# Routing a batch beside attention: one small operation a step, and a new order of the work behind it

**Profiler page.** One profiled execution on the slowest core, in us unless ns is written; L12 is line 12 of the kernel. 1 busy time (PEld: TensorE's weight loads), 2 busy tenths in 40 slices (PEclk: granted clock), 3 DMA queues, 4 the chain that ended last, 5 costly groups with the idle time before them and its releaser, 6 DMA issues.

```text
span 960.8 us, 16616 instructions
## 1 busy us (share of the span) xinstructions
PE 918.4 (96%) x5115; PEld 759.3 (79%) x5116; DVE 448.7 (47%) x866; ACT 364.0 (38%) x795; POOL 506.0 (53%) x633
## 2 busy tenths in 40 slices
PE   5999999999999799999999999998799999999997
PEld 4888888877776588788888888887688878887886
DVE  5787888878886654522222222222443333433222
ACT  3677777787666222122222222221222222222221
POOL 5656777777771459959859191968871000000000
PEclk9899999999999899999999999999899999999999
DMA  9432332532200547685844243436322010001001
GB/s 207 125 80 43 71 64 76 150 86 43 50 21 37 172 153 242 210 310 202 269 167 165 97 149 114 136 135 222 123 72 59 23 45 23 23 1 44 1 1 44
DMA packets 102292, 102.19 MB, mean 106 GB/s; under 512 B 69712, under 2 KB 69712, under 8 KB 101712
## 3 DMA queue, kind: packets, MB, share of 16 engines
q1 hardware_dynamic: 90400, 73.27, 25.5%
q0 software_dynamic: 4480, 14.68, 5.0%
q10 hardware_dynamic: 7344, 13.37, 3.9%
HBM read 78.50 MB, written 22.81 MB: 105 GB/s over the span
## 4 chain that ended last, share of the span: by engine, by line
PE 85%; DVE 5%; POOL 4%; issue 3%; ACT 2%; DMA 1%; ACTq 0%; DVEq 0%; POOLq 0%; SPq 0%
PE o_ps L1379 7%; PE sc_ps L1331 6%; PE pt_ps L1368 6%; PE d_ps L1630 5%; PE d_ps L1632 5%; PE d_ps L1631 5%; PE y_ps L1493 4%; PE y_ps L1494 4%; PE y_ps L1495 4%; PE g_ps L1607 4%; PE g_ps L1609 4%; PE h_ps L1454 4%; PE g_ps L1608 4%; PE h_ps L1456 4%; PE h_ps L1455 4%
## 5 line engine op out<-in xcount | busy, mean ns | idle before, releaser
L589 POOL TENSOR_TENSOR w<-w_raw,w 128x1024 fp32r<-128x1024 f32 x72 | 172.5, 2396 | 6.0
L1107 DVE TENSOR_TENSOR ht_lo<-ht_ps,ht_hi 128x512 fp32r<-128x512 f32 x56 | 36.2, 686 | 213.0 <-ACT ht_hi L828 213.0
L503 POOL TENSOR_SCALAR w<-w_raw 128x1024 fp32r<-128x1024 f32 (+1 forms) x88 | 87.2, 990 | 76.2 <-PE y_ps L1495 61.0
L745 ACT ACTIVATE probs<-sc_ps,stats 128x768 f32<-128x768 f32 x96 | 95.3, 993 | 20.5 <-DVE stats L929 19.9
L927 DVE TENSOR_REDUCE one_max<-sc_ps 128x1 f32<-128x768 f32 x96 | 92.0, 958 | 7.0 <-PE sc_ps L1331 4.2
L1368 PE MATMUL pt_ps<-ident,probs 128*128 128x128 f32 x576 | 89.6, 277 | 5.1 <-DVE turned_p L955 4.0
L1454 PE MATMUL h_ps<-w,xt_hi 128*128 (+1 forms) x224 | 91.5, 408 | 2.7 <-issue 2.1
L1493 PE MATMUL y_ps<-w,ht_hi 128*128 (+1 forms) x224 | 87.4, 390 | 2.5 <-DVE ht_lo L1107 2.5
L1331 PE MATMUL sc_ps<-k,q 128*128 128x384 f32 x384 | 86.1, 346 | 3.2 <-ACT probs L745 3.2
L833 ACT ACTIVATE y_sb<-y_ps 128x512 f32<-128x512 f32 x28 | 16.7, 598 | 190.5 <-PE y_ps L1495 190.5
L1456 PE MATMUL h_ps<-w,xt_lo 128*128 (+1 forms) x224 | 88.9, 397 | 0.0
(11 more groups left out here) (240 smaller groups left out, 1833.5 us busy)
## 6 DMA issues: line engine op xcount, KB each, us to landing
w_raw<-in_moe_w SPq DMA_DIRECT2D x32, 1024.0 KB, 5.2
y_slots<-y_sb ACTq DMA_DIRECT2D x28, 256.0 KB, 2.0
x_slots<-x_sb SPq DMA_DIRECT2D x27, 256.0 KB, 3.1
k_in<-in_k SPq DMA_DIRECT2D x32, 192.0 KB, 3.1
q_in<-in_q SPq DMA_DIRECT2D x32, 192.0 KB, 3.9
xg<-x_slots ACTq DMA_DIRECT2D x23, 256.0 KB, 3.1
w_raw<-in_moe_w_in SPq DMA_DIRECT2D x4, 1024.0 KB, 4.7
w_raw<-in_moe_w_out SPq DMA_DIRECT2D x4, 1024.0 KB, 5.2
```

Of the source, the lines that this page charges most:

```text
L589: G.tensor_tensor(lo, src, hi.bitcast(F32), ALU.subtract).then_inc(w_sem, 1)
```

**Timings so far.**

| | before |
|---|---|
| runs | 965.1, 959.65, 960.52 us, median 960.52 |
| profiled execution | 962.49 us, its span 960.8 us, granted clock 0.987 |
| TensorE busy | 918.4 us (96%) |
| VectorE busy | 448.7 us (47%) |
| ScalarE busy | 364.0 us (38%) |
| GpSimd busy | 506.0 us (53%) |
| chain that ended last | PE 85%, DVE 5%, POOL 4%, issue 3%, ACT 2%, DMA 1% |

**Reference program.**

```python
def attn(q, k, v, proj):
    mask = bucket(q)[:, :, :, None] == bucket(k)[:, :, None, :]     # 6 sign bits of q @ proj, k @ proj
    scores = where(mask, scale * q @ k.T, -1e9)
    return softmax(scores) @ v

def moe(x, w_gate, w_noise, noise, w1, w2):
    noisy_logits = x @ w_gate + log1p(exp(x @ w_noise)) * noise
    top2 = the two largest of noisy_logits; top2_w = softmax over these two
    for e in range(8):
        for k in range(2):
            mask = top2[:, k] == e
            out[mask] += top2_w[mask, k, None] * (relu(x[mask] @ w1[e]) @ w2[e])
    return out

def moe2(x, w_in, w_out):
    h = x @ w_in
    return (h - tanh(h)) @ w_out
```

**Patch.** Batch 0's routing is cut into pieces of one operation, or one operation per tile, and each piece has its own step of the loop, counted by `n` from the start of iteration `LIST_FROM`. The ranks' product moves from step 14 to 20 and the first list from 19 to 29; the first gather moves with it, and GpSimd no longer waits for its end. The lanes of batch 0 are worked out behind the loop, and marked while batch 1's noise scale is on its way. TensorE takes the first tile's second half ahead of batch 1's ranks. The gate weights and the cut of the tail are worked out ahead of the second list, and the turns of tiles 1 and 2 move between the products. The semaphore counts follow. `lane0_h` moves to another place in memory.

```diff
--- before.py
+++ after.py
@@ -201,13 +201,13 @@
             lane0_u = sb(a, "lane0_u", [P, 2 * NT], U32)
             short0 = sb(a, "short0", [P, 1])
             key0 = sb(a, "key0", [P, NT], F16)
-            lane0_h = sb(a, "lane0_h", [P, 2, NT], F16)
         with ExitStack() as a:
 
             sb(a, "up_to_y", [P, 9 * DM + 3 * F])
             soft = sb(a, "soft", [P, TT, E])
             noisy = sb(a, "noisy", [P, TT, E])
             idx8 = sb(a, "idx8", [P, TT, 8], U32)
+            lane0_h = sb(a, "lane0_h", [P, 2, NT], F16)
         with ExitStack() as a:
             sb(a, "next_rows", [P, 2, DM])
             tail_hot = sb(a, "tail_hot", [P, 2, BANK], F32R)
@@ -645,13 +645,11 @@
                             split_quarter(n // 4, n % 4)
                     if first and r == 10:
                         pool.wait_ge(zero_fill, 16 * (SLOT_TILES - 2 * N // P))
-                    if isinstance(it, int) and (it, r) == (LIST_FROM + 1, 8):
+                    if isinstance(it, int) and (it, r) == (LIST_FROM + 2, 6):
                         pool.wait_ge(rows_first, 16)
                         pool.wait_ge(first_listed, 1)
                         pool.sem_inc(copy_due, 1)
                         gather_x(first_rows(0), 0, x_rows[0:S]).then_inc(xg_first[0], 16)
-                    if isinstance(it, int) and (it, r) == (LIST_FROM + 1, 10):
-                        pool.wait_ge(xg_first[0], 16)
             over_heads(pool, body)
             place_o(PAIRS - 2, HEADS - 1, 2)
             place_o(PAIRS - 1, HEADS - 1, 4)
@@ -669,7 +667,7 @@
             for c in range(2):
                 for half in range(2):
                     split_piece(1, c, half)
-            pool.wait_ge(routed, 4)
+            pool.wait_ge(routed, 3)
             G.iota(tail_lanes[:], pattern=[[1, 2 * P]], base=0, channel_multiplier=0, allow_small_or_imprecise_dtypes=True).then_inc(tail_consts, 1)
             stage_x(*gathered_after(1, 0))
             for c in range(2, 4):
@@ -994,30 +992,36 @@
                 links[0] += 1
                 ins.then_inc(chain, 1)
 
-            def noisy_logits(b):
+            def noise_part(b):
                 ts = slice(b * NT, (b + 1) * NT)
                 dve.wait_ge(soft_sem, b + 1)
                 link(V.tensor_tensor(noisy[:, ts], soft[:, ts], noise_sb[:, ts], ALU.mult))
+
+            def logit_part(b):
+                ts = slice(b * NT, (b + 1) * NT)
                 link(V.tensor_tensor(noisy[:, ts], lg[:, ts, 0:E], noisy[:, ts], ALU.add))
 
-            def best(b):
-                for t in range(b * NT, (b + 1) * NT):
+            def best(first, end):
+                for t in range(first, end):
                     ins = V.max(top8[:, t, :], noisy[:, t, :])
-                    (link if t % NT == NT - 1 else inner)(ins)
+                    (link if t == end - 1 else inner)(ins)
 
             def best_index(first, end):
                 for t in range(first, end):
                     ins = V.max_index(idx8[:, t, :], top8[:, t, :], noisy[:, t, :])
                     (link if t == end - 1 else inner)(ins)
 
-            def choices(b):
+            def index_values(b):
                 ts = slice(b * NT, (b + 1) * NT)
                 link(V.tensor_copy(idxf[:, ts], idx8[:, ts, 0:2]))
-                if b == 1:
-                    V.tensor_tensor(gap[:], top8[:, :, 1], top8[:, :, 0], ALU.subtract).then_inc(gap_sem, 1)
-                for c in range(2):
-                    link(V.tensor_tensor(pick[:, c, ts], iota_e[:].rearrange("p (o e) -> p o e", o=1).to_broadcast([P, NT, E]),
-                                         idxf[:, ts, c:c + 1].to_broadcast([P, NT, E]), ALU.is_equal))
+
+            def pick_choice(b, c):
+                ts = slice(b * NT, (b + 1) * NT)
+                link(V.tensor_tensor(pick[:, c, ts], iota_e[:].rearrange("p (o e) -> p o e", o=1).to_broadcast([P, NT, E]),
+                                     idxf[:, ts, c:c + 1].to_broadcast([P, NT, E]), ALU.is_equal))
+
+            def add_choices(b):
+                ts = slice(b * NT, (b + 1) * NT)
                 V.tensor_tensor(both[:].rearrange("p (t e) -> p t e", e=E)[:, ts], pick[:, 0, ts], pick[:, 1, ts], ALU.add).then_inc(both_sem, 1)
 
             def mark_lanes(c, first, n, lane):
@@ -1025,65 +1029,58 @@
                 V.tensor_tensor(lane_hot[:, j:j + n], lanes[:].rearrange("p (o k) -> p o k", o=1).to_broadcast([P, n, P]),
                                 lane.rearrange("p (j o) -> p j o", o=1).to_broadcast([P, n, P]), ALU.is_equal).then_inc(lanes_sem, 1)
 
-            def first_list(it, r):
-
-                at = (it - LIST_FROM, r)
-                if at == (0, 4):
+            def first_list(n):
+
+                if n == 4:
                     dve.wait_ge(route_in, 80)
                     dve.wait_ge(route_consts, 7)
                     dve.wait_ge(token_consts, 1)
-                    noisy_logits(0)
-                elif at == (0, 6):
-                    best(0)
-                elif at == (0, 8):
-                    best_index(0, NT // 2)
-                elif at == (0, 10):
-                    best_index(NT // 2, NT)
-                elif at == (1, 0):
-                    choices(0)
-                elif at == (1, 4):
+                    noise_part(0)
+                elif n == 5:
+                    logit_part(0)
+                elif n in (6, 7, 8):
+                    best(2 * (n - 6), 2 * (n - 6) + 2)
+                elif 9 <= n < 9 + NT:
+                    best_index(n - 9, n - 8)
+                elif n == 15:
+                    index_values(0)
+                elif n in (16, 17):
+                    pick_choice(0, n - 16)
+                elif n == 18:
+                    add_choices(0)
+                elif n == 21:
                     link(V.scalar_tensor_tensor(key0[:], both[:, 0:NT * E].rearrange("p (t e) -> p t e", e=E)[:, :, 0], -8.0 * P,
                                                 place0[:, 0:NT * E].rearrange("p (t e) -> p t e", e=E)[:, :, 0], ALU.mult, ALU.add))
-                    first_lanes(0)
-                elif at == (1, 5):
-                    first_lanes(1)
-                elif at == (1, 10):
-                    link(V.tensor_tensor(picked0[:], pick[:, :, 0:NT, :].rearrange("p c t e -> p c (t e)"),
-                                         place0[:, 0:NT * E].rearrange("p (o n) -> p o n", o=1).to_broadcast([P, 2, NT * E]), ALU.mult))
-                    link(V.tensor_reduce(slot0_f[:], picked0[:].rearrange("p c (t e) -> p (c t) e", e=E), AX.X, ALU.add))
-                elif at == (2, 0):
-                    link(V.tensor_copy(slot0_u[:], slot0_f[:]))
-                    link(V.tensor_scalar(lane0_u[:], slot0_u[:], P - 1, None, ALU.bitwise_and))
-                    link(V.tensor_copy(lane0_h[:].rearrange("p c t -> p (c t)"), lane0_u[:]))
-                elif it == LIST_FROM + 2 and r in (2, 4, 6, 8):
-                    n = (r - 2) // 2
-                    mark_lanes(n // 2, n % 2 * (NT // 2), NT // 2, lane0_h[:, n // 2, n % 2 * (NT // 2):(n % 2 + 1) * (NT // 2)])
-                elif at == (2, 10):
-                    link(V.tensor_scalar(short0[:], place0[:, NT * E:NT * E + 1], 9.0 * P, -1.0, ALU.min, ALU.mult))
-                    V.tensor_scalar(gap_rows[0:1, NT:TT + 1, 0:1].rearrange("p t e -> p (t e)"), short0[0:1, 0:1].to_broadcast([1, NT + 1]),
-                                    9.0 * P, None, ALU.add).then_inc(gap_set, 1)
-
-            def first_lanes(half):
-
-                ts = slice(half * (NT // 2), (half + 1) * (NT // 2))
-                V.tensor_tensor(lane_hot[:, TT + NT:][:, ts], lanes[:].rearrange("p (o k) -> p o k", o=1).to_broadcast([P, NT // 2, P]),
-                                key0[:, ts].rearrange("p (j o) -> p j o", o=1).to_broadcast([P, NT // 2, P]), ALU.is_equal).then_inc(first_hot, 1)
-
-            def first_sums(it, r):
-
-                at = (it - LIST_FROM, r)
-                if at == (1, 2):
-                    dve.wait_ge(scored, 12 * it + r + 3)
+                elif 22 <= n < 22 + NT:
+                    t = n - 22
+                    V.tensor_tensor(lane_hot[:, TT + NT + t, :], lanes[:], key0[:, t:t + 1].to_broadcast([P, P]), ALU.is_equal).then_inc(first_hot, 1)
+
+            def first_sums(n, r):
+
+                if n == 20:
+                    dve.wait_ge(scored, 12 * LIST_FROM + n + 3)
                     link(V.tensor_scalar(place0[:], sc_ps[:, r % 2, 0, HALF:HALF + BLOCKS], 8.0 * P, None, ALU.add))
-                elif at == (1, 7):
-                    dve.wait_ge(scored, 12 * it + r + 3)
+                elif n == 29:
+                    dve.wait_ge(scored, 12 * LIST_FROM + n + 3)
                     V.tensor_copy(slot_token[:, 0:1], sc_ps[:, r % 2, 0, HALF:HALF + 1]).then_inc(first_listed, 1)
+
+            def lanes_of_first_batch():
+
+                link(V.tensor_scalar(short0[:], place0[:, NT * E:NT * E + 1], 9.0 * P, -1.0, ALU.min, ALU.mult))
```

(56 more changed lines are left out.)

**Outcome.** The edit hardly moved the run time (-0.37%).

| | before | after |
|---|---|---|
| median of 20 runs | 961.54 us | 958.9 us |
| lowest to highest | 958.25 to 965.32 us | 955.14 to 961.13 us |
| profiled execution | 962.49 us | 955.14 us |
| its span | 960.8 us | 953.4 us |

The ratio of the timed runs is 0.9963, with a 95% interval of 0.9953 to 0.9973: about 3.6 us less. The medians differ by 2.6 us. The profiled execution of after is the fastest of its 20, so the two spans differ by 7.4 us, more than the kernels do. To see what belongs to the change I cut each trace at the same points: the starts of the 5th, 67th, 93rd and 96th (last) row maximum of attention, and the end of GpSimd's split of the first half of the third expert's weights. Each length is a difference of two times of a trace.

What follows compares the result with a forecast made beforehand. TensorE was taken to bound attention, and VectorE the list behind it. From 960.5 us, less 2.5 in attention, less 0.4 in GpSimd's chain, plus 0.4 for the clock: 958.0 us, range 955.7 to 960.9.

Steps and rivals of the forecast that it cites:

- 2.5 us of an idle time of 3.9 us: Attention steps carrying batch 0's routing: dealing VectorE's operations out one a step returns 2.5 of TensorE's 3.9 us lost.
- the collisions with the splits: In attention: VectorE's operations are stretched where GpSimd runs its weight split, so the rest of the 3.9 us stays.
- the ranks would come about 0.5 us later: Behind attention on VectorE: ranks come about 0.5 us later, their list is bound by VectorE, so little is gained.
- TensorE's earlier arrival would end as a longer wait for GpSimd's weight split: Gate weights first save TensorE some 2 us by the second tile; at 392 us it only waits longer than 0.58.
- the wait of 2.2 us for batch 1's choices: Behind attention on TensorE: the first expert product moves into this 2.2 us wait.
- GpSimd's chain: Behind attention: gains the 0.56 us wait ahead of GpSimd's iota, less 0.15 for a later first list: 0.4 us.
- set the clock against that at 0.4 us: TensorE's granted clock may fall to 0.57 for some 4 us behind a longer wait at 392 us: 0.4 us taken off.

**Why the prediction was right, and where its terms were off.**

**What made the kernel faster.** The main cause is the stretch of attention that carries batch 0's routing: it went from 81.09 to 77.36 us, and to 77.35 to 77.40 in four more traces that have this part of the change. With this part alone the kernel took 957.04 and 957.79 us where before took 962.3 and 961.91 (ratios 0.9941, with 0.9921 to 0.9962, and 0.996, with 0.9944 to 0.9976). With only the rest of the change it took 962.23 us (ratio 0.9998, with 0.9984 to 1.0012): no difference is seen.

**How.** VectorE had slack in every second step, but got its extra operations in bursts. With everything changed but the bursts put back, the stretch was 79.73 us and the kernel took 961.95 us, against 959.56 for the changed kernel beside it. So 2.35 us of the stretch's 3.7 hang on one operation a step, and 1.36 on the rest: lane arithmetic and marking moved behind the loop, and the ranks, the first list and its gather in later steps. A burst cost more than its own 0.5 us when it pushed VectorE's 2-element operation of the next step beside GpSimd's weight split: it then took 1.05 us instead of 0.16, and ended within 0.01 us of the split. In the same step of the changed kernel it started 0.02 us ahead of the split and took 0.16 us. The Trainium skill says of this, in "SBUF — State Buffer", section "SBUF: two separate sides", that VectorE and GpSimd share one pair of ports as an exclusive lock: of a VectorE operation with two inputs in SBUF and a GpSimd one that reads SBUF, the one that starts first has the pair for its whole instruction, and "the other fully blocks". The trace agrees: 236.84 against 236.83 us. The stretching didn't vanish. Over the stretch's 26 steps these 2-element operations take 3.5 us more than 0.16 us each with the bursts put back, and 3.6 us in the changed kernel, with four of them over 0.5 us in either. What differs is what TensorE waits for VectorE's copy: 4.0 us in all before, 3.0 with the bursts, 1.1 in the changed kernel, where two of the four are followed by no wait. So the gain isn't that fewer operations collide, but that a step with a collision no longer carries a burst as well; this last is read from the timelines, and no run tests it apart.

**The size of that term.** The prediction took 2.5 us of an idle time of 3.9 us for it, keeping 1.4 back for the collisions with the splits. That term was undersized: 3.7 us came back. TensorE's idle time in the stretch fell by 2.8 us, from 4.22 to 1.41 (the 3.9 were read from windows that end 13 us earlier), close to the 2.5 taken. Its busy time, whose ends are modelled and of which the prediction took nothing, fell by another 0.9.

**Behind attention.** The step that said the ranks would come about 0.5 us later held: from the last row maximum to the first operation on them it was 15.16 us and is 15.62. The step that said TensorE's earlier arrival would end as a longer wait for GpSimd's weight split held too: 0.58 us became 2.20 us, and 2.55 in a second trace. What it didn't name is that the wait of 2.2 us for batch 1's choices would come back as one of 3.3 us for the marked lanes.

**GpSimd's chain.** Here the prediction took 0.4 us: 0.56 for a wait that goes, less 0.15 for a later first list. The chain from attention's last row maximum to the third expert's weights became 1.12 us shorter, and 1.00 us in a second trace. The wait went, but the first gather came 0.18 us earlier and not later (22.44 us behind that row maximum before, 22.26 after). The term missed was another gather. Before, it ran beside VectorE's marking of the second list and took 1.61 us, the others 0.95; with the gate weights taken first the marking comes later and the same gather takes 0.95 (the last of the four then 1.10). Going ahead of the splits also cut VectorE's small gate operations, from 2.0 to 2.4 us each for the longest three to 0.23 at most. TensorE didn't wait for those, but GpSimd did: they are the wait that went.

**What was given back.** The prediction set the clock against that at 0.4 us. What came back was more: with only the part behind attention the chain gained 1.14 us and the kernel nothing that the runs can tell. TensorE's granted clock shows where it can go. Over the timed runs, span x (1 - clock) is 13.7 to 14.4 us in the five sets of runs that had VectorE's new order behind attention, and 10.9 to 12.4 in the four without. One such fall is seen in the second trace of the changed kernel: after a wait of 2.55 us for the weight split the clock was 0.57 from 388 to 392 us, 1.7 us lost on the path. After a wait of 5.34 us, in the kernel with batch 1's ranks put back ahead of the first tile's second half, it was 0.51 from 385 to 392 us. But in the trace with only the part behind attention changed there is no fall behind the wait, of 2.36 us. There the clock stays at 1.00 up to 666 us, and from there to 684 us it takes 5.1 us, where in before it takes 3.4. The Trainium skill, "TensorE: Matmul & The Clock Gate", section "What's actually happening", has two states of the clock, 1.2 and 2.4 GHz, of which activity releases the faster; the traces agree, with matmuls 0.43 us apart in such a stretch and 0.23 outside. The slow stretch from 315 to 323 us, in the first tile, gave back nothing: before had two of 4 us there, at 317 and at 334 us, with the same 3.4 us in all.

**The sum.** By the traces: -3.7 in attention, -1.1 and -1.0 in GpSimd's chain, and behind it -0.3 us in the first trace and +1.8 in the second (570.60 against 568.84). Unrounded that is -5.2 and -2.9, and the timed ratio says -3.6. The forecast of 958.0 us was near 958.9 in part by luck. The gain in attention and what came back behind it were both taken too small, in opposite directions, and the forecast set out from 960.5 us, the median of three runs, where twenty gave 961.5.

**What stays open.** Whether the part behind attention is worth nothing or costs 1 to 2 us once the part in attention is there. With both, the kernel's ratios to before are 0.9963 and 0.9968, with the part in attention alone 0.9941 and 0.996, and the intervals overlap. Measured beside each other, the part in attention alone took 957.04 us where both took 959.56, so a cost is the likelier. That the clock is what takes its gain is seen in single traces and agrees with the means of the timed runs, but no run held the clock fixed, so as the only cause it is argued and not shown.

**What to carry to other kernels.**

When a side job is fed to an engine between the steps of a full pipeline, it's not the sum of its busy time that counts but the largest piece in one step: pieces of 0.2 to 0.4 us, one a step, went into the idle time for the most part, where bursts of 0.5 us and more did not. Where operations of two engines stretch each other, place them by who is on the path: here the gather away from the marking, and the small operations before the long splits. And ahead of a point where TensorE waits for another engine, shortening TensorE's work buys only a longer wait, and the clock may fall behind it. Test each part of such a change alone: here one part may do better without the other.

**What was not expected of the hardware.**

- The first loads decide a few microseconds of each execution: the same instructions up to the 5th row maximum took 28.74 to 31.76 us in eight traces, with two traces of one kernel at 28.74 and 30.52. The granted clock goes with it: it was below 1 from 21 to 26 us in the shortest, from 21 to 32 in the longest. Two single profiles differed by 7.4 us where the kernels differ by 3.6.
- After nearly equal waits for the same operation the clock fell in one trace (2.55 us, then 0.57 from 388 to 392 us) and not in others (2.20 and 2.36 us, then 1.00).
- A gather by GpSimd takes 1.60 to 1.61 us beside VectorE's marking in three traces and 0.95 in the five where the marking comes later. VectorE's operations of a few elements take up to 2.4 us beside GpSimd's splits.
